# Gate of the first layer as max(h, min(q*q, 1)): a square on ScalarE for a maximum on VectorE, and the halves of h earlier in the fill

### Which function is being tuned?

```python
X = fft(fft(x, axis=1), axis=2).real          # x: 2 x 3008 x 256, fp32
x = X.reshape(6016, 256)

h = x @ w_in1                                  # 256 -> 2048
g = where(h >= 1, h, where(h <= -1, 0, (h + 1) ** 2 / 4))
x = g @ w_out1                                 # 2048 -> 256

h = x @ w_in2                                  # 256 -> 2048
g = maximum(0.01 * h, h)
out = g @ w_out2                               # 2048 -> 256
```

### Which lines change?

ScalarE writes q = relu(h/2 + 1/2) as before and, after the high part of the unit before, squares it in place. VectorE's maximum of h and q is gone, and its last step is now max(min(q*q, 1), h) instead of min(q, 1) * h. For h at or above 1, q*q is at least 1 and the result is h; between -1 and 1 it is (h + 1)**2 / 4, which is never below h; below -1 it is 0. In slots below 19 VectorE makes the halves of h before the low part of g, and from slot 19 on after it, where it made them in all slots before.

```diff
--- before.py
+++ after.py
@@ -120,7 +120,7 @@
         x1_hi_done, x1_lo_done = sem("x1_hi_done"), sem("x1_lo_done")
         r_done, r_out, xm_in, e_done = sem("r_done"), sem("r_out"), sem("xm_in"), sem("e_done")
         eo_done, h1_done, a1_done = sem("eo_done"), sem("h1_done"), sem("a1_done")
-        top_done, g1_done, leak_done, g2_done = sem("top_done"), sem("g1_done"), sem("leak_done"), sem("g2_done")
+        q1_done, g1_done, leak_done, g2_done = sem("q1_done"), sem("g1_done"), sem("leak_done"), sem("g2_done")
         g1_hi_done, g1_lo_done, b1_done = sem("g1_hi_done"), sem("g1_lo_done"), sem("b1_done")
         y1_hi_done, y1_lo_done = sem("y1_hi_done"), sem("y1_lo_done")
         a2_done, g2_hi_done, g2_lo_done, b2_done = (sem("a2_done"), sem("g2_hi_done"), sem("g2_lo_done"),
@@ -735,7 +735,12 @@
                     act.wait_ge(g1_done, m - 1 + FB * j)
                 w = cols2(m)
                 nc.scalar.activation(a1[m % 2][:, 0:w], h1[m % 4][:, 0:w], ACT.Relu, bias=half[:],
-                                     scale=0.5).then_inc(a1_done, 1)
+                                     scale=0.5).then_inc(q1_done, 1)
+
+            def square(m, j):
+                w = cols2(m)
+                act.wait_ge(q1_done, m + 1 + FB * j)
+                nc.scalar.activation(a1[m % 2][:, 0:w], a1[m % 2][:, 0:w], ACT.Square).then_inc(a1_done, 1)
 
             def leaky(n2, j):
 
@@ -759,6 +764,8 @@
                     upper(m, j)
                 if 0 <= l < UNITS:
                     split_g1(l, j)
+                if 0 <= m < UNITS:
+                    square(m, j)
                 if g % FB == 0 and 0 < g < UNITS:
                     split_x1(g // FB + j, False)
                 if g % FB == 4 and g >= LAG_B2 + FB:
@@ -871,6 +878,13 @@
                 nc.vector.tensor_tensor(g2[n2 % 2][:, 0:w], h2_bank(n2)[:, 0:w], g2[n2 % 2][:, 0:w],
                                         ALU.max).then_inc(g2_done, 1)
 
+            def halves(n, j):
+                h, e, p0 = h1[n % 4], e_full[n % 2], ROWS - cols2(n)
+                dve.wait_ge(e_done, n + 1 + FB * j)
+                nc.vector.tensor_tensor(h[:, 0:PAIRS], e[:], eo_bank(n)[:, PAIRS:ROWS], ALU.add)
+                nc.vector.tensor_tensor(h[:, ROWS - 1 - p0:PAIRS - 1:-1], e[:, p0:PAIRS],
+                                        eo_bank(n)[:, PAIRS + p0:ROWS], ALU.subtract).then_inc(h1_done, 1)
+
             def split_g2(n2):
                 w = cols2(n2)
                 if n2 == UNITS - FB:
@@ -883,7 +897,7 @@
             def slot(g, j):
 
                 n, m, l, n2 = g - 1, g - 2, g - LAG_B1, g - LAG_A2
-                h, f = h1[n % 4], n % FB
+                f = n % FB
                 if 0 <= n < UNITS:
                     if f == 0:
                         dve.wait_ge(xm_in, 16 * (n // FB) + 16 + 16 * j)
@@ -892,11 +906,8 @@
                     dve.wait_ge(eo_done, n + 1 + FB * j)
                     nc.vector.scalar_tensor_tensor(e_full[n % 2][:], xm[:], w1m[:, f:f + 1], eo_bank(n)[:, 0:PAIRS],
                                                    ALU.mult, ALU.add).then_inc(e_done, 1)
-                if 0 <= m < UNITS:
-                    dve.wait_ge(a1_done, m + 1 + FB * j)
-                    w = cols2(m)
-                    nc.vector.tensor_tensor(h1[m % 4][:, 0:w], h1[m % 4][:, 0:w], a1[m % 2][:, 0:w],
-                                            ALU.max).then_inc(top_done, 1)
+                if 0 <= n < UNITS and g < LAG_A2:
+                    halves(n, j)
                 if 0 <= l < UNITS:
                     split_g1(l, j)
                 if g % FB == 0 and 0 < g < UNITS:
@@ -909,21 +920,17 @@
                     r = 4 if tile < TILES - 1 else 3
                     nc.vector.tensor_copy(y_out[:, 2:r, :].rearrange("p r d -> p (r d)"),
                                           p_y2[1][:, 0:(r - 2) * D]).then_inc(y2_dve, 1)
-                if 0 <= n < UNITS:
-                    dve.wait_ge(e_done, n + 1 + FB * j)
-                    nc.vector.tensor_tensor(h[:, 0:PAIRS], e_full[n % 2][:], eo_bank(n)[:, PAIRS:ROWS], ALU.add)
-                    p0 = ROWS - cols2(n)
-                    nc.vector.tensor_tensor(h[:, ROWS - 1 - p0:PAIRS - 1:-1], e_full[n % 2][:, p0:PAIRS],
-                                            eo_bank(n)[:, PAIRS + p0:ROWS], ALU.subtract).then_inc(h1_done, 1)
+                if 0 <= n < UNITS and g >= LAG_A2:
+                    halves(n, j)
                 if 0 <= n2 < UNITS:
                     maximum(n2, j)
                     if n2 >= UNITS - FB:
                         split_g2(n2)
                 if 0 <= m < UNITS:
-                    dve.wait_ge(top_done, m + 1 + FB * j)
+                    dve.wait_ge(a1_done, m + 1 + FB * j)
                     w = cols2(m)
                     nc.vector.scalar_tensor_tensor(h1[m % 4][:, 0:w], a1[m % 2][:, 0:w], 1.0, h1[m % 4][:, 0:w],
-                                                   ALU.min, ALU.mult).then_inc(g1_done, 1)
+                                                   ALU.min, ALU.max).then_inc(g1_done, 1)
                 if g % FB == 2 and FB < g < UNITS + FB:
                     tile = g // FB - 1
                     for d in range(2):
```

### What did one profiled run look like?

The page is one execution under the profiler, slowest core; times in us unless marked ns, Lnnn a source line. Parts: engine busy times, 40 slices in busy tenths (PEclk is TensorE's granted clock), DMA queues, the critical chain, the costliest instruction groups (busy, mean ns, idle before and its releaser), DMA issues.

```text
span 1024.2 us, 17766 instructions
## 1 busy us (share of the span) xinstructions
PE 1005.7 (98%) x6018; PEld 883.7 (86%) x6018; DVE 780.0 (76%) x1503; ACT 512.8 (50%) x920; POOL 232.4 (23%) x184
## 2 busy tenths in 40 slices
PE   9799899999999999999999999999999999999997
PEld 4576788888888888888889889889888888889997
DVE  1699788877877877877887787787787787786654
ACT  4355555544544544544554554454554454454443
POOL 1000122222222222222222222222222222223210
PEclk9899999999999999999999999999999999999999
DMA  8872310100100100010010010010010010010000
GB/s 212 283 213 72 90 61 6 52 2 5 53 1 0 26 31 0 5 51 0 5 51 0 5 52 0 5 51 0 5 51 0 5 51 0 0 26 1 2 21 16
DMA packets 25243, 38.62 MB, mean 38 GB/s; under 512 B 3471, under 2 KB 16666, under 8 KB 25214
## 3 DMA queue, kind: packets, MB, share of 16 engines
q1 hardware_dynamic: 25214, 38.25, 13.2%
HBM read 25.76 MB, written 12.47 MB: 37 GB/s over the span
## 4 chain that ended last, share of the span: by engine, by line
PE 96%; DVE 1%; DMA 1%; ACT 0%; SPq 0%; issue 0%; DVEq 0%
PE p_h L448 25%; PE p_y2a L448 14%; PE p_y2b L448 14%; PE p_eo L448 14%; PE p_y1a L448 13%; PE p_y1b L448 13%; PE p_so L448 2%; PE p_se L448 1%; DMA alternating_sums<-m_row 0%; DMA x_raw<-x 0%; DVE h L898 0%; DVE g_lo L865 0%; DMA stage_scratch<-wraw 0%; DVE e_full L893 0%; DVE y_lo L932 0%
## 5 line engine op out<-in xcount | busy, mean ns | idle before, releaser
L426 POOL TENSOR_TENSOR g_lo<-g,g_hi 128x512 fp32r<-128x512 f32 x176 | 228.6, 1299 | 751.3 <-DVE g_lo L865 749.3
L746 ACT ACTIVATE g<-p_h 128x512 f32<-128x512 f32 (+1 forms) x184 | 109.1, 593 | 257.8 <-PE p_h L448 257.8
L893 DVE SCALAR_TENSOR_TENSOR e_full<-xm,w1m,p_eo 128x256 f32<-128x256 f32 x183 | 87.9, 480 | 176.5 <-PE p_eo L448 176.4
L753 ACT CAST g_hi<-g 128x512 fp32r<-128x512 f32 (+1 forms) x192 | 117.7, 613 | 182.0 <-DVE g L871 182.0
L925 DVE SCALAR_TENSOR_TENSOR h<-a,h 128x512 f32<-128x512 f32 (+1 forms) x192 | 158.4, 825 | 0.0
L737 ACT ACTIVATE a<-h,half 128x512 f32<-128x512 f32 (+1 forms) x192 | 137.0, 713 | 16.5 <-DVE h L916 16.4
L448 PE MATMUL p_h<-y_hi,wi_hi 128*128 128x512 f32 (+1 forms) x368 | 144.3, 392 | 0.8 <-ACT y_hi L779 0.8
L448 PE MATMUL p_h<-y_hi,wi_lo 128*128 128x512 f32 (+1 forms) x368 | 144.0, 391 | 0.0
L448 PE MATMUL p_h<-y_lo,wi_hi 128*128 128x512 f32 (+1 forms) x368 | 142.3, 392 | 0.0
L871 DVE TENSOR_TENSOR g<-p_h,g 128x512 f32<-128x512 f32 (+1 forms) x184 | 125.4, 681 | 8.8 <-ACT g L746 7.9
L898 DVE TENSOR_TENSOR h<-h,a 128x512 f32<-128x512 f32 (+1 forms) x192 | 130.0, 677 | 1.1 <-ACT a L737 1.1
(11 more groups left out here) (126 smaller groups left out, 2127.9 us busy)
## 6 DMA issues: line engine op xcount, KB each, us to landing
z<-stage_scratch SPq DMA_DIRECT2D x24, 256.0 KB, 3.2
out<-y_out SPq DMA_DIRECT2D x46, 128.0 KB, 2.3
x_raw<-x SPq DMA_DIRECT2D x16, 256.0 KB, 6.4
tw<-twid SPq DMA_DIRECT2D x24, 128.0 KB, 3.0
stage_scratch<-s SPq DMA_DIRECT2D x8, 384.0 KB, 3.1
wi_raw<-w_in SPq DMA_DIRECT2D x4, 512.0 KB, 6.9
wo_raw<-w_out SPq DMA_DIRECT2D x4, 512.0 KB, 8.9
wraw<-w_in SPq DMA_DIRECT2D x4, 512.0 KB, 4.8
```

The source lines that it names most:

```text
L426: nc.gpsimd.tensor_tensor(g2_lo[l2 % 2][:, 0:w], g2[l2 % 2][:, 0:w], f32(g2_hi[l2 % 2][:, 0:w]), ALU.subtract).then_inc(g2_lo_done, 1)
L746: nc.scalar.mul(g2[n2 % 2][:, 0:w], h2_bank(n2)[:, 0:w], 0.01).then_inc(leak_done, 1)
L753: nc.scalar.copy(g2_hi[n2 % 2][:, 0:w], g2[n2 % 2][:, 0:w]).then_inc(g2_hi_done, 1)
L893: nc.vector.scalar_tensor_tensor(e_full[n % 2][:], xm[:], w1m[:, f:f + 1], eo_bank(n)[:, 0:PAIRS], ALU.mult, ALU.add).then_inc(e_done, 1)
```

### How long did it take before?

| | |
|---|---|
| median of 3 runs | 1025.94 us |
| lowest, highest | 1024.07, 1027.97 us |
| the profiled execution | 1026.06 us, span 1024.2 us |
| granted TensorE clock, mean | 0.991 |
| PE busy | 1005.7 us (98%) |
| DVE busy | 780.0 us (76%) |
| ACT busy | 512.8 us (50%) |
| POOL busy | 232.4 us (23%) |

### Did it help?

Run time stayed within half a per cent, down by 0.23%.

| | before | after |
|---|---|---|
| median, 20 runs each | 1025.56 us | 1022.75 us |
| lowest, highest | 1024.07, 1027.97 us | 1020.24, 1026.58 us |
| the profiled execution, span | 1024.2 us | 1020.5 us |
| DVE busy | 780.0 us (76%) | 656.2 us (64%) |
| ACT busy | 512.8 us (50%) | 612.5 us (60%) |

The ratio is 0.9977, with a 95% interval of 0.9966 to 0.9988: about 2.8 us faster by the medians, for 124 us of VectorE's work taken away and 100 us given to ScalarE.

What follows compares the result with a forecast made beforehand. TensorE was taken to set the pace from about 130 us, leaving gains only in the fill. The terms 0.55 + 0.67 + 0.55 + 0.3 + 1.4 = 3.5 us off 1025.9 gave 1022.4 us, range 1019.5 to 1026.0.

Steps and rivals of the forecast that it cites:

- the long later part would not move: From about 130 us on, TensorE sets the pace, so some 900 us of the kernel should keep their length.
- The feared loss: Second layer's gate pushed 0.05 us past its slack in some 170 slots: 8.5 us, 1031 us; slower by over 0.5%: 0.08.
- the square would cost ScalarE 0.71 us: In each of the 192 slots, ScalarE's added pass takes at most 0.71 us, as the Relu of the same shape.
- The terms of the sum in the fill: Up to about 110 us: shorter TensorE waits and clock won back, 0.55 + 0.67 + 0.55 + 0.3 + 1.4 = 3.5 us.
- The short waits of TensorE up to the end of slot 15: In the fill, TensorE's wait of 0.55 us at 86.8 us was expected gone, winning 0.55 us.
- The two waits near 93 us: TensorE's waits at 92.2 us (0.67, expected gone) and 93.8 us (1.09, about halved), counted as 0.67 + 0.55 us.
- The half clock behind that idle time: After the idle time at 92 to 94 us, clock 0.57 for 4 us costs about 1.7 us; 1.4 expected back.
- The wait of 2.35 us near 108 us: TensorE's wait at 108.2 us loses only 0.3 us, hanging mostly on y's low parts and ScalarE's longer list.

### Why was the prediction right in its time, and where its steps were not?

**The main cause.** The change made the kernel 0.23% faster (0.9977, interval 0.9966 to 0.9988) because one VectorE pass of 0.68 us is gone from each slot of the fill, the first 110 us, where VectorE was busy for 65.2 of the 70 us from 40 to 110 (56.5 after) and TensorE had to wait for it. A hidden block is TensorE's first product for one unit of 128 features, one a slot, counted from 0. The stretch from the start of block 12 to that of block 18 took 22.2 us before and 19.1 after. It took 19.1 us in every kernel that had the new gate in the fill (four traces) and 21.0 to 22.2 in every one that had not (four traces). With the new gate in the fill alone the kernel had a ratio of 0.9980 (0.9968 to 0.9992) to the kernel before; with the new gate in the later slots alone, 1.0001 (0.9992 to 1.0011).

**That the long later part would not move: right.** The prediction held that TensorE sets the pace after the fill. There VectorE's busy share fell from 78.7 to 65.2 us in 100 and ScalarE's rose from 49.7 to 59.4, and from hidden block 20 to the end all eight traces take 907.8 to 908.2 us. The four with the new gate in the later slots take 907.8 to 907.9 and the others 908.1 to 908.2, so some 0.3 us are won there. The feared loss, the square delaying the second layer's gate, did not come: TensorE stayed busy for all of the 100 us, and ScalarE still stood idle 1.27 us before that gate in the slot near 602 us.

**That the square would cost ScalarE 0.71 us: an upper bound, and it measured 0.62.** The Relu beside it, with a bias read from memory, takes 0.714. The Trainium skill, page "ScalarE: Activation LUTs", section "What ACT_TABLE_LOAD costs", gives 186 ns + 0.833 ns a column for an activation with immediate scale and bias, and some 93 ns more for a bias operand; an estimate by it is 613 and 706 ns for 512 columns, and the trace agrees with both (621 and 714 ns as means, with some smaller instructions among them). The same section puts 1.3 us and more on each switch to another set of functions; no such gap stands between Relu, copy and square in the trace, where each starts before the one ahead has ended (for one unit at 103.61, 104.23 and 104.74 us, for 0.74, 0.62 and 0.65 us).

**The terms of the sum in the fill: right in kind, near in size.** Their total was forecast as 3.5 us; in the pair of traces they come to 3.3.

- The short waits of TensorE up to the end of slot 15 were put at 0.55 us, gone; the stretch from block 12 to there is 0.60 shorter.
- The two waits near 93 us for the next tile's high and low parts were 0.67 and 1.09, and were to shrink by 1.22 in all. They are 0.29 and 0.56 now, and the stretch around them is 0.92 shorter. The first was forecast gone, and is not: in ScalarE's list the square (0.63 us) now stands just ahead of those copies, which start at 91.85 and 92.10 us, and TensorE is ready for their results at 92.33.
- The half clock behind that idle time was to give back 1.4. Before, twelve matmuls after it took 2.57 + 1.07 us; after, at full clock, 1.38 + 0.70. That is 1.56 won, half of the whole stretch's 3.06 us. Granted were 0.57 at 94 to 98 us behind the waits of 0.67 and 1.09 and 1.00 behind those of 0.29 and 0.56. The Trainium skill has TensorE's clock fall to half after idle time, in "TensorE: Matmul & The Clock Gate", section "What's actually happening"; this pair of traces agrees. But a longer wait did not always bring the half clock: with the halves early and the old gate the waits there were 0.20 and 1.76 us and the clock stayed whole, and with the new gate and the halves in their old place it stayed whole behind a wait of 3.04 us near 68 us. Near 94 us it fell in three of the four traces with the old gate in the fill and in none of the four with the new one. So this term came true where the half clock had been, and it is not won in every execution.
- The wait of 2.35 us near 108 us was to lose 0.3, and it lost 0.21. But this belongs to the later slots and not to the fill: it ends in slot 19, the first with the gate of the later slots, and it is 2.14 us in all four traces with the new gate there and 2.35 or 2.36 in the four others. VectorE has the low parts of y and of a weight first (0.69, 0.68 and 0.68 us), and of the pass that is gone behind them 0.30 us turned into waiting for ScalarE's high part of g:

```profile
104.89 0.69 DVE L872 TENSOR_TENSOR g_lo<-h,g_hi 128x512 fp32r<-128x512 f32 x1 [0.30 <-ACT g_hi L729]
```

- A wait of 0.77 us for the high part of y near 104 us is missing among the waits that the prediction named. It is the same in all eight traces, so the sum did not suffer.

**What the prediction did not see: a loss earlier in the fill.** It looked for stalls where TensorE had them before. In the changed kernel VectorE and ScalarE are ahead of where they were, and at 58.7 and 57.1 us they reach the instruction that folds the next tile's rows. These return from DRAM at 62.8 us, hardly earlier than in the kernel before (63.0). The engines stood there for 4.08 and 5.74 us (0.74 and 2.94 before), with the work behind it in their lists held up too. TensorE used up its g and waited 1.40 and 0.31 us, and the clock fell to 0.65 for 4 us, so that three hidden blocks (8 to 11) took 12.73 us where they had taken 8.85: 3.9 us given back in that execution. With the fold, and TensorE's transform of the folded rows, moved two slots later the three blocks took 8.78 us, and from block 12 to 18 it stayed at 19.09 us. That is shown for traced executions.

How much of it is in the median is open. With the move the change has 0.9938 (0.9914 to 0.9962) to the kernel before, but the move alone, with the old gate, has 0.9971 (0.9953 to 0.9988) where I had expected 1.000. So the move is worth 3 us with the old gate and some 4 with the new one (0.9938 against 0.9977, from two chips). The change on top of the move is 0.9938 / 0.9971 = 0.9967, and 0.9977 without it; this difference is inside the intervals. Since the kernel before has no such stall in its trace, it may have it in those executions where the rows come later; this is argued, not shown. In the traces without the move they came between 62.8 and 66.1 us, and the longest stall, 3.04 us, goes with the latest. With the old gate in the fill one trace had the rows at 64.6 us and no such stall (9.01 us for the three blocks), another, with the halves early, had them at 65.2 and waits of 0.54 and 0.78 us (10.82). None of the longer executions of the kernel before was traced.

So it is luck in part that the time came within 0.4 us of the forecast. The sum had no term for this stall, which in the traced execution took back more than the 3.3 us that the sum's terms had won.

**What made the two profiled spans differ by 3.7 us, more than the medians.** The changed kernel's trace began its first hidden block 1.8 us earlier, ahead of any gate, so this is not the change's. It was also spared the half clock near 110 us, another 1.5. That this is the change's is not shown. With the new gate in the fill two kernels had that half clock (15.06 and 14.83 us from block 18 to 20) and two had not (13.26 and 13.27), and one with the old gate had not either (13.63). All three without it had the halves early in the fill; the four with the halves behind the low part of g all had it, and so had one of the four with early halves. One trace of each can't tell whether the order has a part in it; in the medians the order alone brought nothing, and over its 12 runs the mean granted clock was 0.9912, against 0.9925 over 35 of the kernel before on the same chip. So the forecast of 1022.4 us is to be held against the median of 1022.75 alone; the 1020.5 us of the profiled span say nothing for or against its total.

**Of the change's two parts only one counts.** The prediction put both into one sum. The new gate with the halves in their old place has 0.9971 (0.9957 to 0.9986), the halves early with the old gate 1.0005 (0.9991 to 1.0018). With the order alone TensorE waits at other places instead: 0.48 us for g's low part near 90 us and 1.76 us for the next tile's low part near 97.

### What carries over to other kernels?

Where one engine is full all along and another has room, a pass moved between two others pays only in the stretch in which the full engine still waits: here 3.1 us between hidden blocks 12 and 18, in a fill of 110 us, and 0.3 us in the 908 after it, by the traces. When the feeding engines get faster, go through their lists for the next instruction that waits for a transfer: an engine that runs its list in order turns its lead into idle time there, and all the work listed behind that wait comes late; place such an instruction behind the work that does not need the transfer. Compare two traces by TensorE's own progress, stretch by stretch, before believing the difference of their spans: in this pair 1.8 of 3.7 us were the start, and 1.5 a half clock that is not shown to be the change's, against a loss of 3.9 and gains of 4.3 elsewhere.

### What did the runs show of the hardware beyond the question?

VectorE's last step of the gate, the same instruction with the same shapes, took 849 ns as a mean between 200 and 990 us in the kernel before and 676 in the changed one:

```profile
L925 DVE SCALAR_TENSOR_TENSOR h<-a,h 128x512 f32<-128x512 f32 (+1 forms) x157 | 133.3, 849 | 0.0
```

```profile
L932 DVE SCALAR_TENSOR_TENSOR h<-a,h 128x512 f32<-128x512 f32 (+1 forms) x156 | 105.4, 676 | 0.0
```

It is not the operation (multiply before, maximum after): in the fill, where GpSimd is idle, the old form took 700 ns as a mean, and in a kernel with the new gate in the fill and the old one in the later slots it is slow again there (846). The timelines of one slot, the kernel before first, then the changed one, show what differs:

```profile
606.29 1.30 POOL L426 TENSOR_TENSOR g_lo<-g,g_hi 128x512 fp32r<-128x512 f32 x1 [3.61 <-DVE g_lo L865]
...
606.64 0.69 DVE L871 TENSOR_TENSOR g<-p_h,g 128x512 f32<-128x512 f32 x1
607.24 0.91 DVE L925 SCALAR_TENSOR_TENSOR h<-a,h 128x512 f32<-128x512 f32 x1
```

```profile
601.97 1.29 POOL L426 TENSOR_TENSOR g_lo<-g,g_hi 128x512 fp32r<-128x512 f32 x1 [3.62 <-DVE g_lo L872]
602.12 0.60 ACT L751 ACTIVATE g<-p_h 128x512 f32<-128x512 f32 x1 [1.27 <-PE p_h L448]
602.75 0.69 DVE L878 TENSOR_TENSOR g<-p_h,g 128x512 f32<-128x512 f32 x1 [0.35 <-ACT g L751]
603.36 0.68 DVE L932 SCALAR_TENSOR_TENSOR h<-a,h 128x512 f32<-128x512 f32 x1
```

Before, it started 0.35 us ahead of the end of GpSimd's instruction and took 0.91; after, it starts once GpSimd has ended and takes 0.68. The maximum ahead of it runs while GpSimd's instruction does, wholly before and for 0.51 us after, and takes 0.69 both times; one of its inputs is in PSUM. The Trainium skill, page "SBUF — State Buffer", section "Who interferes with whom", has a VectorE instruction with two SBUF inputs contend with a GpSimd instruction that reads SBUF, and one with a single SBUF input not; the trace agrees in both. The 0.23 us are less than the 0.35 of overlap, with GpSimd's ends only roughly known. Over all units with 512 columns between 200 and 990 us, the last step took 901 ns where it started under GpSimd's instruction in the kernel before (126 units, 0.35 us of overlap as a mean) and 685 where it did not (18 units). In the changed kernel it took 728 ns with 0.15 us of overlap (18 units) and 682 with none (125 units). No run isolated this, and it costs nothing here, since VectorE has room in that part.
